# Tile results with tokens as rows in the first stage of an mLSTM, attention and mixer kernel

## The diff under test

- `cell` has the queries (or weights) on the stationary side, so that the result has tokens as rows and 41 columns per head. The states of a pair of heads are copied by ScalarE into a block-diagonal tile `cwide`, so that one product serves both heads. `back` and `y_evac` are gone. Two PSUM banks take turns for `cell`.
- The loop has NT + 2 turns instead of NT + 3. Two of the value projections move behind the first two score units of the next stage.
- The output gate is 1 + tanh(x / 2), with the factor 2 in the denominator, instead of the sigmoid; its loads are issued between the tiles' loads on SyncE, and its six pieces are computed at turns 0, 1, 2, 4, 6 and 8.
- The gate chain runs on one chunk at a time; the gates are loaded by two broadcast DMAs on two queues instead of six.
- Weighing the values (`vw`) goes from VectorE to GpSimd. Fewer warm-up products; the first weight pieces come later.

```diff
-WARM_UP = 30
-KEEP_UP = 3
+WARM_UP = 24
+KEEP_UP = 2
...
-        tail = {NT - 1: v0[0:1], NT: v0[1:3] + [k0], NT + 1: [v0[3], k1, q0], NT + 2: [q1] + v0[4:]}
+        tail = {NT - 1: v0[0:2], NT: [k0, k1, q0, q1], NT + 1: v0[2:4]}
+        late_v = v0[4:]
...
-        for t in range(NT + 3):
+        for t in range(NT + 2):
             if t < NT:
                 order.append(("scores", t))
-            if B < t + 1 < NT:
+            if B <= t + 1 < NT:
                 order.append(("egrow", t + 1))
+            if t >= 2:
+                order.append(("xT", t - 2))
+            if t + 1 < NT:
+                order.append(("expo", t + 1))
             if 1 <= t <= NT:
                 order.append(("cell", t - 1))
                 if t - 1 < NS:
                     order.append(("state", t - 1))
-            if t + 1 < NT:
-                order.append(("expo", t + 1))
-            if t + 1 == B:
-                order.append(("egrow", t + 1))
-            if 2 <= t <= NT + 1:
-                order.append(("back", t - 2))
-            if t >= 3:
-                order.append(("xT", t - 3))
...
-        order += [("att", 0), ("att", 1)]
+        order += [("att", 0), ("att", 1)] + late_v
...
-        GATE_PARTS = [(0, P), (P, 2 * P), (2 * P, 4 * P), (4 * P, S)]
-        CHAIN_A = {0: 2, 3: 3}
-        CHAIN_B = {1: 2, 4: 3}
-        first_at = {3 + 2 * j: j for j in range(N_FIRST)}
+        CHAIN_A = {2 * c - 4: c for c in range(2, CHUNKS)}
+        CHAIN_B = {2 * c - 3: c for c in range(2, CHUNKS)}
+        first_at = {7: 0, 9: 1, 10: 2, 11: 3}
...
-            for k_ in range(3):
-                sp.dma_start(fgs[BH * k_:BH * (k_ + 1), :], fg).then_inc(gates_in, 16)
-                sp.dma_start(brel[BH * k_:BH * (k_ + 1), :], ig).then_inc(gates_in, 16)
+            sp.dma_start(fgs[:, :], fg.unsqueeze(0).to_broadcast([3, BH, S])).then_inc(gates_in, 16)
...
+            act.dma_start(brel[:, :], ig.unsqueeze(0).to_broadcast([3, BH, S])).then_inc(gates_in, 16)
...
+            def gate_tanh(j):
+                part = slice(OG_ORDER[j] * NT // OP, (OG_ORDER[j] + 1) * NT // OP)
+                act.wait_ge(og_in[j], 16)
+                nc.scalar.activation(sig[:, part, :], sig[:, part, :], ACT.Tanh, scale=0.5).then_inc(sig_ok, 1)
...
+            def widen_state(t):
+                after_read(act, ("state", t))
...
+                for half in range(2):
+                    rows = slice(HALF * half, HALF * (half + 1))
+                    last = nc.scalar.activation(cwide[t % RC][rows, :, half, :], by_pair(cst[t % RC])[rows, :, :], ACT.Copy)
+                last.then_inc(wide_ok, 1)
...
             def cell(t):
-                claim(("cell", t))
-                def to(half, a):
-                    rows, col = slice(HALF * (a % 2), HALF * (a % 2 + 1)), 512 * half + P * (a // 2)
-                    return ps_cell[rows, col:col + P]
+                ps = claim(("cell", t))
+                by_half = ps[:, 0:VW].rearrange("p (f a c) -> p f a c", f=2, a=PAIRS)
                 if t >= B:
-                    after_read(pe, ("state", t - B))
+                    pe.wait_ge(wide_ok, t - B + 1)
                     pe.wait_ge(qg_ok, t - B + 1)
                     for a in range(PAIRS):
-                        for half in range(2):
-                            rows = slice(HALF * half, HALF * (half + 1))
-                            nc.tensor.matmul(to(half, a), cst[(t - B) % RC][rows, HD1 * a:HD1 * a + HALF],
-                                             qg[t % 2][rows, a, :], start=(a < 2), stop=True, skip_group_check=True)
+                        nc.tensor.matmul(by_half[:, :, a, :], qg[t % 2][:, a, :], cwide[(t - B) % RC][:, a, :, :],
+                                         start=(a == 0), stop=True, skip_group_check=True)
                 after_read(pe, ("scores", t))
-                for half in range(2):
-                    for a in range(PAIRS):
-                        h = PAIRS * half + a
-                        last = nc.tensor.matmul(to(half, a), vone[t % RA][:, HD1 * h:HD1 * h + HALF],
-                                                prb[t % 2][:, h, :], start=(t < B and a < 2), stop=True,
-                                                skip_group_check=True)
+                for h in range(H):
+                    cols = slice(HD1 * h, HD1 * (h + 1))
+                    last = nc.tensor.matmul(ps[:, cols], prb[t % 2][:, h, :], vone[t % RA][:, cols],
+                                            start=(t < B and h == 0), stop=True, skip_group_check=True)
                 last.then_inc(full(("cell", t)), 1)
```

More of the change, by code:

```diff
@@ L33 @@
 HD1 = HD + 1
-BLK = HALF + HD
-WARM_UP = 30
-KEEP_UP = 3
+WARM_UP = 24
+KEEP_UP = 2
 NEG = -1.0e30
@@ L133, in mlstm_moe_mixer @@
         main.at(0)
-        KW, VW, CW = H * HD + HALF - HD, H * HD1 + HALF - HD1, PAIRS * HD1 + HALF - HD1
+        KW, VW, CW = H * HD + HALF - HD, H * HD1, PAIRS * HD1
         kq, knat, vone = [], [], []
@@ L154, in mlstm_moe_mixer @@
         cst = [main(f"cst{r}", [P, CW]) for r in range(RC)]
+        cwide = [main(f"cwide{r}", [P, PAIRS, 2, HD1]) for r in range(RC)]
         ctmp = [main(f"ctmp{r}", [P, PAIRS * HD1]) for r in range(2)]
-        yT = [main(f"yT{r}", [P, PAIRS, P]) for r in range(2)]
         dn = main("dn", [P, 3, H])
@@ L377, in mlstm_moe_mixer @@
             elif kind == "cell":
-                take(key, ("B4",))
+                take(key, ("B4", "B5"))
             elif kind == "state":
                 take(key, ("B7",))
-            elif kind == "back":
-                take(key, ("B6",))
             elif kind == "xT":
@@ L425, in mlstm_moe_mixer @@
         OG_ORDER = [0, 3, 1, 4, 2, 5]
-        OG_EARLY = 2
+        TANH_AT = {0: 0, 1: 1, 2: 2, 4: 3, 6: 4, 8: 5}
+        OG_LOAD_AT = {1: (0, 1), 3: (2, 3), 6: (4, 5)}
         og_in = [sem(f"og_in{r}") for r in range(OP)]
@@ L445, in mlstm_moe_mixer @@
         xn_ok = sem("xn_ok")
+        wide_ok = sem("wide_ok")
         xd_ok = sem("xd_ok")
@@ L472, in mlstm_moe_mixer @@
         NCONST = 4
-        NPADS = 2 * RA + RC
+        NPADS = RA + RC
         DMAS_TILE = 4
@@ L486, in mlstm_moe_mixer @@
             piece_at.setdefault(XT_LAST + 1 + (j - N_TOK) * (NU + 2 - XT_LAST) // (NPIECE - N_TOK), []).append(j)
-        SIG_AT = 2
-        GATE_PARTS = [(0, P), (P, 2 * P), (2 * P, 4 * P), (4 * P, S)]
-        CHAIN_A = {0: 2, 3: 3}
-        CHAIN_B = {1: 2, 4: 3}
-        FIRST_CUT = {1: 2, 4: 3}
-        SECOND_CUT = {2: 2, 5: 3}
-        first_at = {3 + 2 * j: j for j in range(N_FIRST)}
+        CHAIN_A = {2 * c - 4: c for c in range(2, CHUNKS)}
+        CHAIN_B = {2 * c - 3: c for c in range(2, CHUNKS)}
+        FIRST_CUT = {2 * c - 3: c for c in range(2, CHUNKS)}
+        SECOND_CUT = {2 * c - 2: c for c in range(2, CHUNKS)}
+        first_at = {7: 0, 9: 1, 10: 2, 11: 3}
         sp_pieces = [[]] + [list(range(N_FIRST + RW * f, N_FIRST + RW * (f + 1))) for f in range(3)]
@@ L498, in mlstm_moe_mixer, with chunk @@
         sp_pieces.append(list(range(N_FIRST + 3 * RW, NPIECE)))
-        def part_of(c):
-            return next(k_ for k_, (lo, hi) in enumerate(GATE_PARTS) if hi > c * P)
+        def chunk(c):
+            return slice(c * P, (c + 1) * P)
         def as_f32(ap):
@@ L572, in _ @@
                 load_kv(t)
+                for j in OG_LOAD_AT.get(t, ()):
+                    part = slice(OG_ORDER[j] * NT // OP, (OG_ORDER[j] + 1) * NT // OP)
+                    sp.dma_start(sig[:, part, :], og[:, part, :]).then_inc(og_in[j], 16)
             for f in range(PHASES):
@@ L627, in _ @@
                 nc.gpsimd.memset(knat[r][:, H * HD:KW], 0.0).then_inc(pads_zero, 1)
-                nc.gpsimd.memset(vone[r][:, H * HD1:VW], 0.0).then_inc(pads_zero, 1)
-            for z in cst:
-                nc.gpsimd.memset(z[:, PAIRS * HD1:CW], 0.0).then_inc(pads_zero, 1)
             def gate_left(part):
-                cols = slice(*GATE_PARTS[part])
+                cols = chunk(part)
                 pool.wait_ge(cut_ok, 2 * part - 1)
@@ L640, in gate_parts, with weigh_values @@
                     .then_inc(parts_ok, 1)
+            def weigh_values(t):
+                pool.wait_ge(tile_in[t % RA], 16 * DMAS_TILE * (t // RA + 1))
+                after_read(pool, ("expo", t))
+                if t >= 2:
+                    after_pe(pool, ("state", t - 2))
+                nc.gpsimd.tensor_tensor(vw[t % 2][:, :, :], vone[t % RA][:, :].rearrange("p (h c) -> p h c", h=H),
+                                        dec[t % 2][:, :, P - 1:P].to_broadcast([P, H, HD1]), ALU.mult)\
+                    .then_inc(vw_ok, 1)
             pool.wait_ge(parts_ok, 1)
-            for r in range(2, RA):
-                nc.gpsimd.memset(kq[r][:, :, :, :], 0.0).then_inc(kq_zero[r], 1)
+            nc.gpsimd.memset(kq[3][:, :, :, :], 0.0).then_inc(kq_zero[3], 1)
             gate_left(1)
             gate_parts(1)
+            for z in cwide:
```

(133 more changed lines are left out.)

## The computation

```python
for t in range(S):
    m_new = np.maximum(f_gate[:, :, t] + m, i_gate[:, :, t])
    f_stab = np.exp(f_gate[:, :, t] + m - m_new)
    i_stab = np.exp(i_gate[:, :, t] - m_new)
    C = f_stab[:, :, None, None] * C + i_stab[:, :, None, None] * np.einsum('bhd,bhe->bhde', vt, kt)
    n = f_stab[:, :, None] * n + i_stab[:, :, None] * kt
    h_tilde = np.einsum('bhde,bhe->bhd', C, qt)
    denom = np.maximum(np.abs(np.einsum('bhd,bhd->bh', n, qt)[:, :, None]), 1.0)
    y[:, :, t] = (1.0 / (1.0 + np.exp(-o_gate[:, :, t]))) * h_tilde / denom
x = y as (batch, token, head * 40); x = experts(x); out = mixer(x)
```

## Baseline

| what | value |
|---|---|
| time, median of 3 runs | 389.46 us (388.23 to 389.57) |
| the profiled execution: its time | 387.18 us |
| its span | 385.3 us |
| TensorE (PE) busy | 355.7 us, 92% |
| VectorE (DVE) busy | 207.4 us, 54% |
| ScalarE (ACT) busy | 168.4 us, 44% |
| GpSimd (POOL) busy | 68.1 us, 18% |

### One profiled run, no edit

One profiled execution on the slowest core, in us unless ns is written; L12 is line 12 of the kernel. 1 busy time (PEld: TensorE's weight loads), 2 busy tenths in 40 slices (PEclk: granted clock), 3 DMA queues, 4 the chain that ended last, 5 costly groups with the idle time before them and its releaser, 6 DMA issues. The chain is left out here.

```text
span 385.3 us, 7526 instructions
## 1 busy us (share of the span) xinstructions
PE 355.7 (92%) x2920; PEld 308.3 (80%) x2920; DVE 207.4 (54%) x439; ACT 168.4 (44%) x377; POOL 68.1 (18%) x79
## 2 busy tenths in 40 slices
PE   8979699998788999999977988999999999999996
PEld 3668577787676988988855878979899899899896
DVE  4976968765479778687887543641121321132122
ACT  7377364544467677476666433431111111111110
POOL 4353545430001111000543340000000000000000
PEclk9998799999999999999998999999999999999999
DMA  7962335300604133030342110000000100010001
GB/s 220 269 203 70 110 111 141 106 2 1 165 0 125 43 75 91 2 74 10 84 111 73 43 62 0 2 1 3 0 2 0 68 2 0 2 68 2 0 0 70
DMA packets 12067, 23.19 MB, mean 60 GB/s; under 512 B 1504, under 2 KB 8416, under 8 KB 12032
## 3 DMA queue, kind: packets, MB, share of 16 engines
q1 hardware_dynamic: 10832, 19.22, 17.7%
q10 hardware_dynamic: 864, 1.97, 1.7%
q0 software_dynamic: 336, 1.51, 1.4%
HBM read 17.59 MB, written 1.97 MB: 51 GB/s over the span
## 5 line engine op out<-in xcount | busy, mean ns | idle before, releaser
L1572 PE MATMUL psS<-w_ch_hi,rT_lo 128*128 128x320 f32 x144 | 44.5, 309 | 0.0
L1572 PE MATMUL psS<-w_ch_lo,rT_hi 128*128 128x320 f32 x144 | 44.4, 309 | 0.0
L1572 PE MATMUL psS<-w_ch_hi,rT_hi 128*128 128x320 f32 x144 | 44.3, 308 | 0.0
L1271 DVE SCALAR_TENSOR_TENSOR rT_lo<-psB,rT_hi 128x512 fp32r<-128x512 f32 x18 | 12.5, 692 | 49.1 <-ACT rT_hi L908 49.1
L1271 DVE SCALAR_TENSOR_TENSOR rT_lo<-psBcell,rT_hi 128x512 fp32r<-128x512 f32 x18 | 12.5, 692 | 47.3 <-ACT rT_hi L908 47.3
L822 ACT ACTIVATE pr<-psS,negmax 128x768 f32<-128x768 f32 (+5 forms) x48 | 30.1, 638 | 12.7 <-issue 8.7
L908 ACT ACTIVATE rT_hi<-psBcell 128x512 fp32r<-128x512 f32 x18 | 10.8, 599 | 52.1 <-PE psBcell L1282 52.1
L908 ACT ACTIVATE rT_hi<-psB 128x512 fp32r<-128x512 f32 x18 | 10.8, 599 | 50.6 <-PE psB L1282 50.6
L1282 PE MATMUL psS<-ks,qs 128*128 128x512 f32 (+3 forms) x128 | 30.1, 361 | 0.0
L1141 DVE TENSOR_REDUCE negmax<-psS 128x1 f32<-128x768 f32 (+5 forms) x48 | 27.5, 616 | 4.2 <-PE psS L1467 4.2
L1572 PEld LDWEIGHTS psS<-w_ch_hi,rT_hi 128*128 128x128 f32 x144 | 27.0, 188 | 1.3
(11 more groups left out here) (305 smaller groups left out, 910.9 us busy)
## 6 DMA issues: line engine op xcount, KB each, us to landing
kq<-in_k_q SPq DMA_DIRECT2D x24, 160.0 KB
ks<-ks SPq DMA_DIRECT2D x8, 384.0 KB, 4.3
vone<-in_v SPq DMA_DIRECT2D x12, 164.0 KB
sig<-in_og ACTq DMA_DIRECT2D x6, 320.0 KB, 7.4
knat<-in_kn SPq DMA_DIRECT2D x12, 160.0 KB
raw<-in_w_ch SPq DMA_DIRECT2D x6, 320.0 KB, 2.9
out_x<-fin SPq DMA_DIRECT2D x12, 160.0 KB, 1.9
raw<-in_w_tok SPq DMA_DIRECT2D x4, 384.0 KB, 4.1
```

The costliest lines, as they stand in the source:

```text
L1271: nc.vector.scalar_tensor_tensor(rT[t % RR][1][:, :], ps[:, :], 0.0, as_f32(rT[t % RR][0][:, :]), ALU.max, ALU.subtract).then_inc(free(key ...
L1572: last = nc.tensor.matmul(ps[:, 512 * (a % 2):512 * (a % 2) + D], lw, rw, start=(m == 0 and j == 0), stop=(m == CM - 1 and j == 2))
```

## Forecast, written ahead of the run

In the first stage TensorE was taken to set the pace later, and a wait, with the gate chain on VectorE, earlier. 5 us dearer less 12 us won gave 7 us off: 382 us, range 374 to 391.

## On the chip

The kernel now needs 0.93% more time.

The changed kernel takes 392.26 us (389.76 to 394.49, 10 runs), the kernel before on the same chip 388.40 us (386.95 to 389.57, 10 runs): a ratio of 1.0093, 95% interval 1.0065 to 1.0121. It is slower by nearly 1%; the forecast was 382 us, and 392.26 lies above its range of 374 to 391. The profiled execution took 392.64 us, its span is 390.8 us. Times are medians of the runs; a ratio is that of the runs' means, so it can differ a little from the ratio of two medians.

A forecast was written before the change was run, and what follows sets the result against it.

The forecast's parts named there:

- the start: Head of the kernel, where VectorE waits 3.5 us for the sixth gate load: some 2 us to be won.
- the price of the new products: First stage, per tile: 24 full-array products take 2.9 us, 1.0 us more, less 0.53 for back-transposes; 5 us for twelve tiles.
- My slower case: Each new product in the first stage costs the full 0.17 us: 19 us against 12 won, 396 us; slower given 0.18.
- the thin stretch: 40 to 50 us, TensorE waiting while VectorE runs the two-chunk gate chain: smaller gate pieces win back some 6 us.
- the drain: 90 to 100 us, TensorE idle 2.9 us while the last tile drains: one turn shorter, some 4 us won.

## Review

### Why the prediction was wrong

The main cause of the slowdown is the start. The change loads each gate array by one broadcast DMA of 144 KB instead of three loads of 48 KB; the first scan of the gate chain, which everything waits for, started at 9.2 us instead of 6.7, and the masked scores of the first tile at 17.9 us instead of 13.5. With six small loads put back, three on each of the same two queues, the scan started at 4.7 us and the kernel took 385.2 us, 0.9971 of the kernel before (0.9942 to 1.0000), while the whole change stands at 1.0093 (1.0065 to 1.0121). The kernel before, given only the two broadcast loads, went from 387.3 to 392.6 us, 1.0145 (1.0108 to 1.0183). The start is not the whole of the miss: with it mended, the rest of the change won 0.3% (0 to 0.6%), where I had forecast 2%.

- The step that failed: I said that the start would win some 2 us of a 3.5 us wait for the gate loads. I read the wait as one for the last of six issues in a row, and took fewer issues for an earlier end. The wait grew to 6.0 us and the first masked scores came 4.4 us later, so this term was wrong by 4.4 + 2 = 6.4 us: 2.5 of the 4.4 are the later scan, 1.9 the lower clock after it. The 2 us did come where the loads stayed small: with six of them on two queues the scan started at 4.7 us instead of 6.7.
- Why the broadcast was late: the queue that carried one array shows 51 packets for 48 rows as one broadcast, 96 as three loads, which is 48 + 3 and 48 + 3 x 16. The Trainium skill's page DMA: Bandwidth & Descriptors, section Why a DMA increments its semaphore by 16 and not by 1, says that each DMA engine of a transfer closes it with an increment, and that their number is the largest, up to 16, that divides the outermost sizes of both sides. The packets agree: the broadcast, with an outermost size of 3, was worked off by 3 engines, with 16 rows of 3 KB each. No kernel tried here changed the number of engines and left the number of loads, so this reason is argued, not shown by itself. Size alone does not explain the wait: two loads of 320 KB, issued just as early in the kernel before, landed within 4.2 us, while the broadcast of 144 KB held the scan for 8.5 us after its issue.
- TensorE's clock is the smaller part of the late start. After 5.6 us without work the granted clock was 0.50, that is 1.2 GHz, and the first scores took 1.86 us instead of 1.16; from the first exponents to the first masked scores it took 4.6 us, and 2.7 with the warm-up made long enough to keep 2.4 GHz. That warm-up ended after the gates were ready, so the masked scores came only 1.3 us earlier, and the kernel took 391.5 us, 1.0113 of the one before (1.0082 to 1.0144), which shows no gain.
- Right: the price of the new products. I estimated 2.9 us a tile for 16 products of 41 columns and 8 of 82 on the whole array, and they cost 1.92 + 1.06 = 2.98 us. My slower case, in which each costs the 0.17 us of a transpose, did not happen; 23.0 us for 192 is 0.12 us each. No row gave the price for fewer columns, so that the estimate held is in part luck. The trace shows what goes with the price: loading the stationary operands of these 192 products took 22.4 of the 23.0 us, and twice the columns, 82, cost 0.13 us instead of 0.12.
- Half right: the thin stretch. I said that winning it back is worth 6 us against 5 us for the dearer products, so the loop should end 1 us shorter. The stretch at 40 to 50 us did fill (9.76 us busy at full clock, 6.64 at 0.66 before), but from 20 to 80 us TensorE's idle time only fell from 6.3 to 4.2 us, and the loop grew from 69.1 to 70.3 us. With one hop fewer, the transposes of a tile follow its result more closely, and TensorE now waits for the normalised tile nearly every turn, 4.9 us in ten waits. With the weighted values cut into half arrays, 9.4 us of TensorE's work went away and this wait grew by 6.0 us, to 10.9; the loop became 2.9 us shorter, and the kernel took 388.6 us, 1.0052 of the one before (1.0017 to 1.0086). So the loop sits on both: the products, and the chain from the result through VectorE and ScalarE back to TensorE.
- Mis-sized: the drain. I said 4 us for one turn less. From the last masked scores to the attention it took 20.4 us instead of 21.9, 1.5 us less, though two value projections had moved out of it. In the timeline two tiles' results, some 2.8 us each, still stand there in the changed order, and the last tile's normalised result, ready at 99.2 us, is taken up by ScalarE only at 105.5, behind its copies of the projections. Whether either is the reason was not tested.
- The attention stage is 1.5 us longer in the profile of the change and 0.3 us shorter than before with the six loads put back (149.6 us against 149.9), so the two projections moved into it need not cost anything there. The likely reason, not tried, is the clock: from 190 to 220 us the mean granted clock was 0.83 in the profile of the change, and 0.94 in those of the kernel before and of the six loads.

The sum I gave was 5 less 12, in which the loop had 5 less 6, the drain -4 and the start -2. Measured in the traces: loop +1.2, drain -1.5, start +4.4, and +1.5 in the attention stage, which the sum did not have.

### What to carry to other kernels

Before a few small loads are merged into one, look at the outermost size of the merged transfer, and count the packets of a queue that carries only it: by their packets, three loads of 16 rows spread over 16 DMA engines each, one broadcast of 3 x 16 rows over 3. In this kernel a delay at the head went to the end almost in full: twelve tiles moved as one block. And where a chain of engines closes a loop with TensorE, cheaper products can turn into waits: 9.4 us saved there made the loop 2.9 us shorter.

### What the runs showed of the hardware that was not expected

- One broadcast load of 48 rows of 3 KB for each gate array, issued at 0.74 us, held the first scan until 9.2 us (8.6 to 9.3 in three profiles), and until 10.3 us where ScalarE's queue also carried output gates behind it; three loads of the same bytes for each let it start at 4.7 us.
- The same result in half arrays is much cheaper: 192 products of 128 tokens by 41 columns took 23.0 us (120 ns each), 384 products of 64 tokens, two side by side, 13.6 us (35 ns each).
